# Routing logits by four column groups of TensorE, and the feed-forward weights split during the experts

**Profiler page.** One profiled execution on the slowest core, in us unless ns is written; L12 is line 12 of the kernel. 1 busy time (PEld: TensorE's weight loads), 2 busy tenths in 40 slices (PEclk: granted clock), 3 DMA queues, 4 the chain that ended last, 5 costly groups with the idle time before them and its releaser, 6 DMA issues. The chain is left out here.

```text
span 987.6 us, 15020 instructions
## 1 busy us (share of the span) xinstructions
PE 897.8 (91%) x5720; PEld 812.7 (82%) x5721; DVE 523.8 (53%) x790; ACT 463.5 (47%) x712; POOL 170.9 (17%) x190
## 2 busy tenths in 40 slices
PE   6588999999996636999999589999999999999998
PEld 5277889899993235877887479999999999999998
DVE  3677988897742761111111145555555555555554
ACT  6566777676523500110011135655565555555554
POOL 3224433453312421212212100000000000000000
PEclk9687999999997957999999889999999999999999
DMA  4222243312307060444452110000000000000000
GB/s 168 104 73 72 75 146 121 110 60 65 106 17 304 0 256 24 168 159 167 174 209 103 56 33 17 33 17 33 17 32 10 33 17 33 17 17 17 1 25 25
DMA packets 24825, 76.79 MB, mean 78 GB/s; under 512 B 3112, under 2 KB 15712, under 8 KB 22464
## 3 DMA queue, kind: packets, MB, share of 16 engines
q1 hardware_dynamic: 22592, 69.32, 19.8%
q0 software_dynamic: 2176, 6.69, 2.1%
HBM read 63.32 MB, written 12.59 MB: 77 GB/s over the span
## 5 line engine op out<-in xcount | busy, mean ns | idle before, releaser
L1528 PE MATMUL ps_ffn<-w_ffn_hi,g_hi 128*128 128x384 f32 x384 | 130.4, 339 | 1.4 <-DVE g_lo L1510 1.4
L1528 PE MATMUL ps_ffn<-x_hi,w_ffn_hi 128*128 128x384 f32 x384 | 129.3, 337 | 2.6 <-DVE tb L1502 1.4
L1529 PE MATMUL ps_ffn<-x_lo,w_ffn_hi 128*128 128x384 f32 x384 | 128.9, 336 | 0.0
L1530 PE MATMUL ps_ffn<-x_hi,w_ffn_lo 128*128 128x384 f32 x384 | 128.9, 336 | 0.0
L1530 PE MATMUL ps_ffn<-w_ffn_hi,g_lo 128*128 128x384 f32 x384 | 128.5, 335 | 0.0
L1529 PE MATMUL ps_ffn<-w_ffn_lo,g_hi 128*128 128x384 f32 x384 | 128.3, 334 | 0.0
L1502 DVE SCALAR_TENSOR_TENSOR tb<-tb,ps_ffn 128x384 f32<-128x384 f32 x128 | 65.2, 550 | 112.3 <-ACT tb L1453 112.3
L1303 ACT ACTIVATE hid<-ps_moe 128x512 f32<-128x512 f32 x32 | 19.1, 597 | 185.6 <-PE ps_moe L1353 185.6
L1449 ACT ACTIVATE tb<-tb 128x768 f32<-128x768 f32 x64 | 54.2, 846 | 90.0 <-DVE tb L1496 90.0
L1353 PEld LDWEIGHTS ps_moe<-xT,w_expert 128*128 128x128 f32 x768 | 90.7, 196 | 6.5 <-issue 2.5
L1353 PE MATMUL ps_moe<-xT,w_expert 128*128 128x128 f32 x768 | 91.0, 280 | 2.1 <-issue 2.1
(11 more groups left out here) (190 smaller groups left out, 1606.8 us busy)
## 6 DMA issues: line engine op xcount, KB each, us to landing
w_expert<-w_in SPq DMA_DIRECT2D x16, 1536.0 KB, 9.5
qk<-qk_in SPq DMA_DIRECT2D x24, 384.0 KB, 3.1
v<-v_in SPq DMA_DIRECT2D x24, 192.0 KB, 3.1
x_all<-x_sb SPq DMA_DIRECT2D x4, 1152.0 KB, 5.0
xg<-x_all SPq DMA_DIRECT2D x24, 192.0 KB, 2.3
out<-ob SPq DMA_DIRECT2D x24, 192.0 KB, 1.8
re<-a_re_in SPq DMA_DIRECT2D x7, 576.0 KB, 3.6
im<-a_im_in SPq DMA_DIRECT2D x7, 576.0 KB, 3.7
```

Of the source, the lines that this page charges most:

```text
L1528: pe.matmul(out_ap, l_hi, r_hi, start=start, stop=False)
L1529: pe.matmul(out_ap, l_hi, r_lo, start=False, stop=False)
L1530: return pe.matmul(out_ap, l_lo, r_hi, start=False, stop=stop)
```

**Starting point.**

| what | value |
|---|---|
| median of three runs | 987.9 us (987.54 to 990.4) |
| the profiled execution | 989.38 us, span 987.6 us |
| TensorE busy | 897.8 us, 91% of the span |
| VectorE, ScalarE, GpSimd busy | 523.8, 463.5, 170.9 us |
| 302 to 311 us (first turns): TensorE busy, granted clock | 6.28 of 9.00 us, 0.54 |
| 311 to 345.4 us (the other turns) | 25.60 of 34.40 us, 0.93 |
| 345.4 to 352 us, 352 to 372 us (slots and lists) | 1.78 of 6.60 us, 0.50; 8.43 of 20.00 us, 0.59 |
| 392 to 560 us (experts) | 164.30 of 168.00 us, 1.00 |
| 600 to 988 us (feed-forward) | 383.40 of 388.00 us, 1.00 |

**Computes.**

```python
skip_score = x @ w_skip                       # 3072 tokens
do_compute = skip_score > 0
logits = x[do_compute] @ w_gate               # 8 experts
e_idx = argmax(logits); probs = softmax(logits)
for e in range(8):                            # w1[e]: 384 x 1024, w2[e]: 1024 x 384
    y[mask] = gate_w[mask] * (relu(xc[mask] @ w1[e]) @ w2[e])
out[do_compute] = xc + y
...
h = x @ w_in                                  # 384 x 2048
g = h * tanh(softplus(h))
out = g @ w_out                               # 2048 x 384
```

**Modification.**

- `routing`: the copies of rows are gone; TensorE transposes each tile straight from `x_sb` into one of four PSUM banks, and ScalarE (even tiles) and VectorE (odd tiles) take the results out. All 24 transposed tiles are kept.
- The logits are computed in two sets, of 512 and of 256 columns, each with four groups of 32 output columns of TensorE, one for every fourth tile; the result is transposed back in six full 128 x 128 blocks.
- The code is unrolled where it was a loop over turns.
- The products that number the slots (`in_tile`) move from GpSimd to VectorE, ahead of `in_slot`.
- The weights of the first two experts are loaded at the start of `routing`, into buffers of their own.
- The split of the feed-forward weights moves into `experts`: eight pieces of 128 x 1536, one before each expert's loop on ScalarE (high part) and VectorE (low part), loaded through two small staging buffers. The loops of those two engines become one loop per expert.

```diff
@@ -901,18 +901,28 @@
...
-        self.hi = [ctx.enter_context(nc.sbuf_tensor(f"w_ffn_hi{n}", [P, size], F32R))[:] for n in range(2)]
-        self.lo = [ctx.enter_context(nc.sbuf_tensor(f"w_ffn_lo{n}", [P, size], F32R))[:] for n in range(2)]
...
+        self.piece = 2 * size // E_N
...
+    def ffn_buffers(self, nc, ctx):
+
+        size = KD * F2
+        self.hi = [ctx.enter_context(nc.sbuf_tensor(f"w_ffn_hi{n}", [P, size], F32R, side="right"))[:] for n in range(2)]
+        self.lo = [ctx.enter_context(nc.sbuf_tensor(f"w_ffn_lo{n}", [P, size], F32R, side="right"))[:] for n in range(2)]
...
-        self.stage = [r[:] for r in raw]
+        self.stage = [ctx.enter_context(nc.sbuf_tensor(f"w_stage{n}", [P, self.piece], F32))[:] for n in range(2)]
...
+    def part(self, arrays, m):
+
+        per = E_N // 2
+        return arrays[m // per][:, m % per * self.piece:(m % per + 1) * self.piece]
...
-    wr = sb("wr", [P, KD, NE1])
-    RB = 4
-    TURNS = NT // RB
...
-    PIECE = KD * F2 // (TURNS // 3)
...
-    xr = [sb(f"xr{i}", [P, DM]) for i in range(RB)]
-    xrT = sb("xrT", [P, KD, RB * P])
+
+    wr = sb("wr", [P, KD, CG])
+    xT = sb("xT_r", [P, KD, GR, JT * P])
+    lgT = sb("lgT", [P, JT * P])
+    slots_T = sb("slots_T", [2 * TL, P])[:]
...
+    psX = [ps[:, i, 0:DM].rearrange("p (k t) -> p k t", k=KD) for i in range(GR)]
...
+    xT_ok = [sem("xT_ok_act"), sem("xT_ok_dve")]
+    lg_sum = sem("lg_sum"); lgT_ok = [sem("lgT_ok_dve"), sem("lgT_ok_act")]; lg_back = sem("lg_back")
...
         @block.sync
         def _(sp):
-            sp.dma_start(wr[:], w_route).then_inc(w_in_s, 16)
+            sp.wait_ge(wr_ok, 1)
+            sp.dma_start(wr[:, :, 0:NE1], w_route).then_inc(w_in_s, 16)
+            for n in range(2):
+                load_expert(sp, loads, n, n)
+            for m in range(2):
+                load_piece(sp, loads, m)
             sp.wait_ge(zero_ok, 1)
             sp.dma_start(x_all[B * S:ROWS], zeros[:]).then_inc(padded, 16)
-
-            for n in range(2):
-                sp.dma_start(loads.stage[n], loads.ffn_src[n]).then_inc(loads.ffn_in[n], 16)
-            sp.wait_ge(w_lo, 2 * (TURNS // 3))
-            for n in range(2):
-                load_expert(sp, loads, n, n)
...
         def _(pool):
+            pool.memset(wr[:], 0.0).then_inc(wr_ok, 1)
...
-            with pool.Fori(0, NT // RB) as i:
-                for r in range(1, RB, 2):
-                    pool.wait_ge(turned, i * RB + r + 1)
-                    pool.sem_inc(pool_ticks)
-                    pool.tensor_copy(xr[r][:], x_sb[:, bass.ds(i * RB + r, 1), 0:DM].rearrange("p o n -> p (o n)"))\
...
-            pool.wait_ge(tile_ok, 1)
-            for r, x in enumerate((number_f, gw)):
-                pool.tensor_tensor(in_tile[:, :, r * TL:(r + 1) * TL], hot_tile, x[:].broadcast_to([P, NT, TL]), ALU.mult)\
-                    .then_inc(in_tile_ok, 1)
...
         @block.scalar
         def _(act):
             act.preload_act_table_set(LOG_EXP)
-            act.sem_inc(xT_ok, RB)
-
-            def evacuate(i):
-                for r in range(RB):
-                    act.wait_ge(turned, i * RB + r + 1 + RB)
-                    act.activation(xrT[:, :, r * P:(r + 1) * P], ps[:, r, 0:DM].rearrange("p (k t) -> p k t", k=KD), ACT.Copy)\
-                       .then_inc(xT_ok, 1)
-            with act.Fori(0, TURNS // 3) as i:
-                evacuate(i)
-            for n in range(2):
-                act.wait_ge(loads.ffn_in[n], 16)
-                with act.Fori(0, TURNS // 3) as m:
-                    evacuate(m + (n + 1) * (TURNS // 3))
-
-                    cols = bass.ds(m * PIECE, PIECE)
-                    act.activation(loads.hi[n][:, cols], loads.stage[n][:, cols], ACT.Copy).then_inc(w_hi, 1)
+            for t in range(0, NT, 2):
+                act.wait_ge(turned, t + 1)
+                act.activation(xT[:, :, t % GR, t // GR * P:(t // GR + 1) * P], psX[t % GR], ACT.Copy).then_inc(xT_ok[0], 1)
+            act.wait_ge(lg_sum, 2)
+            act.activation(lgT[:, 512:JT * P], ps[:, 5, 0:JT * P - 512], ACT.Copy).then_inc(lgT_ok[1], 1)
             act.wait_ge(diff_ok, 1)
...
         @block.tensor
         def _(pe):
+            def turn(t):
+                if t >= GR:
+                    pe.wait_ge(xT_ok[t % 2], (t - GR) // 2 + 1)
+                for kk in range(KD):
+                    mm = pe.transpose(psX[t % GR][:, kk], x_sb[:, t, kk * P:(kk + 1) * P], ident[:])
+                mm.then_inc(turned, 1)
+
+            def logits(bank, cols):
+
+                for e in range(2):
+                    pe.wait_ge(xT_ok[e], cols.stop * GR // P // 2)
+                for kk in range(KD):
+                    for g in range(GR):
...
+            for t in range(20):
+                turn(t)
             pe.wait_ge(w_in_s, 16)
-            pe.sem_inc(turned, RB)
...
+            logits(4, slice(0, 512))
+            for t in range(20, NT):
+                turn(t)
+            logits(5, slice(512, JT * P))
+            for half, tiles_j in enumerate((range(4), range(4, JT))):
+                pe.wait_ge(lgT_ok[half], 1)
+                for j in tiles_j:
+                    mm = pe.transpose(ps[:, 6 + half, j % 4 * P:(j % 4 + 1) * P], lgT[:, j * P:(j + 1) * P], ident[:])
                 mm.then_inc(lg_back, 1)
-            turn(0)
-            logits(0)
-            with pe.Fori(1, TURNS) as i:
-                turn(i)
-                turn_back(i - 1)
-                logits(i)
-            turn_back(TURNS - 1)
...
-            def copy_rows(i):
-                for r in range(0, RB, 2):
-                    dve.wait_ge(turned, i * RB + r + 1)
-                    dve.tensor_copy(xr[r][:], x_sb[:, bass.ds(i * RB + r, 1), 0:DM].rearrange("p o n -> p (o n)"))\
-                       .then_inc(copied[0], 1)
...
-            def low_part(n, m):
-                cols = bass.ds(m * PIECE, PIECE)
-                dve.wait_ge(w_hi, n * (TURNS // 3) + m + 1)
-                dve.tensor_tensor(loads.lo[n][:, cols], loads.stage[n][:, cols], loads.hi[n][:, cols].bitcast(F32),
-                                  ALU.subtract).then_inc(w_lo, 1)
...
+            for t in range(1, NT, 2):
+                dve.wait_ge(turned, t + 1)
+                dve.tensor_copy(xT[:, :, t % GR, t // GR * P:(t // GR + 1) * P], psX[t % GR]).then_inc(xT_ok[1], 1)
+            dve.wait_ge(lg_sum, 1)
+            dve.tensor_copy(lgT[:, 0:512], ps[:, 4]).then_inc(lgT_ok[0], 1)
+            for half, (lo, hi) in enumerate(((0, 4), (4, JT))):
+                dve.wait_ge(lg_back, half + 1)
+                dve.tensor_copy(lg[:, lo * GR:hi * GR].rearrange("p (j g) e -> p j g e", g=GR),
+                                ps[:, 6 + half, 0:(hi - lo) * P].rearrange("p (j g c) -> p j g c", g=GR, c=CG)[:, :, :, 0:NE1])\
+                   .then_inc(lg_ok, 1)
+            dve.wait_ge(lg_ok, 2)
...
             dve.wait_ge(x_saved, B * 16)
             link(dve.tensor_tensor(hot_tile, iota_l[:].broadcast_to([P, NT, TL]),
                                    slot_tile[:].broadcast_to([P, NT, TL]), ALU.is_equal))
-            dve.sem_inc(tile_ok)
+            for r, x in enumerate((number_f, gw)):
+                dve.tensor_tensor(in_tile[:, :, r * TL:(r + 1) * TL], hot_tile, x[:].broadcast_to([P, NT, TL]), ALU.mult)\
+                   .then_inc(in_tile_ok, 1)
             for m in range(SLOT_PARTS):
                 part = slice(m * NT // SLOT_PARTS, (m + 1) * NT // SLOT_PARTS)
                 shape = [P, NT // SLOT_PARTS, P]
...
+def load_piece(sp, loads, m):
+
+    sp.dma_start(loads.stage[m % 2], loads.part(loads.ffn_src, m)).then_inc(loads.ffn_in[m % 2], 16)
...
         def _(sp):
-            with sp.Fori(0, E_N // 2 - 1) as i:
-                for par in range(2):
-
-                    e = i * 2 + par
-                    done = tiles(sp, e + 1)
-                    sp.wait_ge(y_sum, done)
-                    sp.sem_inc(ticks["sp"])
-                    load_expert(sp, loads, e + 2, par)
+            for e in range(E_N - 2):
+                sp.wait_ge(w_lo, e + 1)
+                load_piece(sp, loads, e + 2)
+                done = tiles(sp, e + 1)
+                sp.wait_ge(y_sum, done)
+                sp.sem_inc(ticks["sp"])
+                load_expert(sp, loads, e + 2, e % 2)
...
         @block.scalar
         def _(act):
-            n = tiles(act, E_N)
             act.sem_inc(h_ok, 2)
-            with act.Fori(0, n) as t:
-                for hf in range(2):
-                    act.wait_ge(h_sum, t * 2 + hf + 1)
-                    act.activation(hid[:, 4 * hf:4 * hf + 4], psH[:, hf].rearrange("p (f t) -> p f t", f=4), ACT.Relu)\
-                       .then_inc(h_ok, 1)
+            for e in range(E_N):
+                act.wait_ge(loads.ffn_in[e % 2], 16 * (e // 2 + 1))
+                act.activation(loads.part(loads.hi, e), loads.stage[e % 2], ACT.Copy).then_inc(w_hi, 1)
```

(112 more changed lines are left out.)

**Forecast.** The prediction saw no engine busy throughout between attention and experts, where six turns pass from engine to engine, and TensorE setting the experts' pace. 987.9 - 26.5 - 2 gave about 960 us, 80% range 953 to 973.

**After the run.** New time over old: 0.9704, so faster.

The changed kernel takes 958.71 us (median of 4 runs, 958.46 to 960.27) against 988.64 us (the three runs above and the profiled one, 987.54 to 990.4); the ratio is 0.9704, 95% interval 0.9682 to 0.9725. The profiled execution spans 957.1 us against 987.6.

What follows compares the result with a forecast made beforehand.

Steps and rivals of the forecast that it cites:

- The slot chain would start near 319 us: Routing: the slot chain starts near 319 us instead of 345.55, 26.5 us gained.
- 11 us of transposes: Routing: transposes of 24 tiles stay, 9.2 us at full clock, up to twice that at 0.54; taken as 11 us.
- 4.1 us of logits: Routing: four groups side by side need one and a half sets of 512 columns, 4.1 us instead of 16.4.
- 2 us for the ends: End of the routing's logits: 2 us for the last copies and the turn back, before the slot chain.
- Four column groups would run side by side: Logits on TensorE: four groups run at the same time, so the logits take 4.1 us instead of 16.4.
- 12.3 us would come back: Logits: if the four column groups ran one after another, 12.3 us would return, 972 us; no separate chance given.
- The split inside the turns: Routing turns: the weight split goes; one low part alone takes VectorE 3.33 us; no separate gain named.
- the 26.5 us: Routing up to the slot chain: the whole gain forecast there, from a start near 319 us instead of 345.55.
- The slot products on VectorE would bring 2 us: Slot products: VectorE alone takes about 1 us for each of two, so TensorE starts about 2 us earlier.
- The split would cost the experts little: Experts: about 1.4 us per piece on ScalarE and 1.7 on VectorE, which idles 69.4 us before 16 results.
- The strongest way to the other side: Experts: eight splits each delay the tile loop by 5 us, 40 us added, about 999 us; slower by over 0.3%: 0.03.

**Why the prediction was right.**

The forecast was 960 us with a range of 953 to 973, and 958.71 us was measured. The gain lies in the routing up to the first slot instruction (`top`), 16.73 us instead of 43.62: 26.89 of the 30.5 us between the two profiled spans. Its main cause is that the products of four column groups run on TensorE at the same time, 11.84 us; the weight split taken out of the turns follows with 7.55. The four parts below are the differences along a row of five kernels from the one before to the changed one, so they add up to 26.89 us by construction; another order of the steps could divide them otherwise.

| part | us of the stretch | shown by |
|---|---|---|
| four column groups of TensorE at the same time | 11.84 | the changed kernel with products over the full width: 28.57 us, 969.24 us in all; 0.41 us of the difference is the transposes ahead of the first set, at a lower clock in that run |
| two long sets after the transposes in place of six turns; with it, copies out of PSUM by two engines and no wait for ScalarE's table load (1.3 us) | 5.81 | difference of that run and the one with six turns and no row copies, 34.38 us |
| the weight split taken out of the turns | 7.55 | the kernel before with this part alone: 36.07 us, 980.06 us in all |
| the row copies taken out (0.82 us of it a higher granted clock in the first set) | 1.69 | the same without the copies: 34.38 us, 979.11 us in all |

- *The slot chain would start near 319 us.* It started at 318.30. The sum behind it was 11 us of transposes, 4.1 us of logits and 2 us for the ends; the trace has 9.04 + 1.53 us, 2.78 + 1.50 us, and 1.9 us left over. Each term is within half a microsecond, so the sum did not come out by errors that cancel.
- *Four column groups would run side by side, though no row of the profile showed it; if not, 12.3 us would come back.* They do: the first set's twelve products took 2.78 us, and 10.46 us when each was spread over the whole array, a factor of 3.76; the records start four at a time within 0.02 us. Without groups the stretch was 11.84 us longer, close to the price named. The Trainium skill, "TensorEngine Tiling (Array Packing)", section "Theoretical Speedup", gives up to four times for a dimension of at most 32; the measured factor lies within that.
- *The split inside the turns was listed among what goes, without a price.* It was inside the 26.5 us only because the new stretch was built up from its own parts. Moved alone, it gave back 7.55 us, and by an indirect way. Beside VectorE's part of the split, two of GpSimd's row copies took 8.24 us instead of 1.16, and TensorE's last set of logits began 3.4 us late. After that idle time the granted clock fell from the upper level (1.00, 2.4 GHz) during the set, to 0.62 on its mean, and the set took 1.7 us longer. The last logits then stood 2.5 us behind the last piece of the split on VectorE.
- *The slot products on VectorE would bring 2 us.* TensorE's 48 slot products started 2.09 us sooner after the comparison of tiles (333.31 - 330.07 = 3.24 us against 362.66 - 357.33 = 5.33), as forecast. The stretch up to the experts became 2.79 us shorter; another 0.90 us of that is the products' own time, 7.25 us against 8.15, at a mean granted clock of 0.74 against 0.66, and 0.2 us went back because the first gather came later. The 0.90 us stood in no term of the forecast and are luck: with the two products on GpSimd as before, the same 48 steps took 6.81 us at 0.79 in one run and 8.13 us at 0.66 in another. With the two products put back on GpSimd the kernel took 962.47 us, and the stretch was 3.1 us longer, 0.9 of it again the clock's.
- *The split would cost the experts little.* One piece takes 1.475 us on ScalarE and 1.75 us on VectorE, against 1.4 and 1.7 forecast, and the experts took 175.87 us instead of 176.40. The strongest way to the other side, 5 us of delay for each of eight experts, did not occur: VectorE still waits 69.4 us for TensorE ahead of its 16 results. The 0.53 us are not the change's work either: the experts' first 8 us ran at a granted clock of 0.74 instead of 0.67.

What stays open: the 48 slot products took 6.81 to 8.15 us in the seven profiles, and the moment at which the granted clock rises from 0.50 (1.2 GHz) differs between runs that leave this part as it was, so about 1 us of each comparison of whole times is not the change's. How the 5.81 us divide between the number of sets, the shared copies out of PSUM and the earlier start was not measured.

**What to carry to other kernels.**

In a stage whose engines hand work to one another, build the new stage up from its own rows and compare the end, rather than pricing what is removed: here the split's 7.55 us were waits and a lower clock, which no busy time of the split itself shows. A product with few output columns can share the array with three others if each writes its own 32 rows of PSUM, and the issue order should go round the groups: group after group, the first set took 5.43 us instead of 2.78. Work that must be done somewhere is best put beside an engine that sets the pace alone: the same split delayed no result in the experts and cost 7.55 us in the routing.

**What was not expected of the hardware.**

- With the products issued group after group, 24 matrix instructions took 5.43 us, about 12.5 steps of 0.436 us. The Trainium skill, "TensorE: Matmul & The Clock Gate", section "The mechanism", says that products start and end strictly in program order. If they did, and the six instructions of a group followed each other, this order would need 21 steps, by an estimate from the step measured here 9.2 us. The measurement differs. The records start singly, then two and then three at a time, and the four that look like first instructions of a group start 0.89 us, two steps, apart; so a group appears to start while the one before it still has instructions to start. Why the distance is two steps, the records do not settle.
- GpSimd and VectorE lengthen each other's work by amounts that busy shares do not show. In the routing before, two row copies on GpSimd took 8.24 us beside two low parts (VectorE's part of the split), against 1.16 us without them, while the low parts took 3.33 us with and without copies beside them. Three comparisons on VectorE took 6.22 us beside two products on GpSimd and 3.49 us without them. The Trainium skill, "SBUF — State Buffer", section "Who interferes with whom", says that a VectorE instruction with two inputs in SBUF contends with a GpSimd instruction that reads SBUF. The row copies and the slot products are of this kind and agree; how the wait is divided in the slot products the rows do not settle. In the experts, the issue of a scatter on GpSimd took 1.57 us beside a low part and 1.00 to 1.02 us elsewhere; what it waits for there was not looked into.
